# Decay-scaled queries and output sums in PSUM, the copy of v on ScalarE, and late gate rows in three parts, in a recurrent attention and expert kernel

## The edit

The decays exp(cum) of all chunks are written to a buffer in device memory and read back, broadcast over the 40 rows of each head; GpSimd multiplies the transposed queries by them ahead of their use. The two parts of the output then go to one PSUM bank (two banks alternate): the carried part starts the sum, the part within the chunk adds to it, and VectorE reads the sum from there. The transposed keys, the queries and the queries set out in blocks, with their zeros, come in one transfer per unit in place of five. ScalarE copies v, two units ahead. In chunk 0 nothing is carried, so those matmuls are left out. The gate rows of chunks 1 to 5 are made in three parts at the ends of units 0, 1 and 2, and their tables in unit 3. ScalarE fills the first gb and lb. TensorE's matmuls on the identity at the start go from 16 to 56, without the wait for the gate rows, and 8 more stand ahead of unit 0.

```diff
...
-def load_qk(eng, keep, q_d, k_d, c, b):
-    eng.dma_start(keep.ktk[b][:], k_d[bass.ds(c * B + b, 1), :, :].rearrange("u r n -> r (u n)")
+def load_qk(eng, keep, qk_d, c, b):
+    eng.dma_start(keep.qk[b][:], qk_d[bass.ds(c * B + b, 1), :, :].rearrange("u r n -> r (u n)")
                   .rearrange("r (g t) -> r g t", t=P)).then_inc(keep.qk_in[b], 16)
-    eng.dma_start(keep.qs[b][:], q_d[bass.ds(c * B + b, 1), :, :].rearrange("u r n -> r (u n)")
-                  .rearrange("r (g t) -> r g t", t=P)).then_inc(keep.qk_in[b], 16)
+def load_scale(eng, keep, ecum_d, c, b):
     for j in range(SG):
-        rows = slice(j * DH, (j + 1) * DH)
         ng = len(range(j, H, SG))
-        eng.dma_start(keep.qd[b][rows, j:(ng - 1) * SG + j + 1:SG, :], q_d[bass.ds(c * B + b, 1), rows, 0:ng * P]
-                      .rearrange("u r n -> r (u n)").rearrange("r (g t) -> r g t", t=P)).then_inc(keep.qk_in[b], 16)
+        eng.dma_start(keep.wq[b % 2][j * DH:(j + 1) * DH, 0:ng, :], ecum_d[b * H + j:(b + 1) * H:SG, bass.ds(c * P, P)]
+                      .rearrange("g (o t) -> o g t", o=1).to_broadcast([DH, ng, P])).then_inc(keep.wq_in[b % 2], 16)
...
-        p_y = m.ps("p_y", [P, 512])
-        p_i = m.ps("p_i", [P, 512])
+        p_y = [m.ps(f"p_y{j}", [P, 512]) for j in range(2)]
         p_u = m.ps("p_u", [P, 512])
         p_t = m.ps("p_t", [P, 512])
-        intra = p_y[:, 0:H * V1].rearrange("p (h v) -> p h v", v=V1)
-        inter = p_i[:, 0:H * V1].rearrange("p (h v) -> p h v", v=V1)
+        ysum = [p_y[j][:, 0:H * V1].rearrange("p (h v) -> p h v", v=V1) for j in range(2)]
...
-                    sp.wait_ge(inter_done, c * B + (b + 1))
-                    load_qk(sp, keep, q_d, k_d, c, b)
+                    load_qk(sp, keep, qk_d, c, b)
+                    sp.wait_ge(qs_done, c * B + (b + 1 - B))
+                    lone(sp)
+                    load_scale(sp, keep, ecum_d, c, b)
...
+            sp.wait_ge(exp_tab, 2)
+            sp.dma_start(ecum_d, ecum[:]).then_inc(ecum_out, 16)
             sp.wait_ge(rows_ready, 4)
+            sp.wait_ge(wq_cleared, 2)
+            sp.wait_ge(ecum_out, 16)
...
-                    nc.gpsimd.tensor_copy(v1[b][:, 0:H, 0:DH], kv[b][:, H:2 * H, :]).then_inc(v1_done, 1)
...
+                        pool.wait_ge(qk_in[b], c * 16 + 16)
+                        lone(pool)
+                        pool.wait_ge(keep.wq_in[b % 2], c * 96 + (b // 2 * 48 - 48))
+                        lone(pool)
+                        nc.gpsimd.tensor_tensor(qs[b], qs[b], keep.wq[b % 2][:], ALU.mult).then_inc(qs_done, 1)
...
+            def keep_v(c, b):
+                act.wait_ge(kv_in[b], c * 16 + 16)
+                act.wait_ge(intra_done, (c * B + b) * NG + NG)
+                nc.scalar.copy(v1[b][:, 0:H, 0:DH], kv[b][:, H:2 * H, :]).then_inc(v1_done, 1)
+            def load_gate(c, b):
...
+            def carry_exps():
+                act.wait_ge(rows_ready, 3)
+                nc.scalar.activation(ecum[:], cum[:], ACT.Exp).then_inc(exp_tab, 1)
...
+            act.wait_ge(decay_made, 14)
+            for h in range(H):
+                nc.scalar.activation(gb[0][:, h, :], late_of[:, 0, :], ACT.Identity, bias=head_of[:, h, :]).then_inc(gb_ready, 1)
+            nc.scalar.copy(keep.lb[0][:], key_of[:]).then_inc(gb_ready, 1)
...
-            gate_exps(0, slice(0, P))
+            key_exps(0, slice(0, P))
+            for b in range(2):
+                keep_v(0, b)
...
+                    keep_v(*(c, b + 2) if b < 2 else (c + 1, b - 2))
                     load(c + 1, b)
+                    if not first_chunk:
+                        load_gate(c + 1, b)
+                    elif b >= 2:
+                        if b == 2:
+                            act.wait_ge(rows_ready, 4)
+                        for n in ((0, 1, 2), (3,))[b - 2]:
+                            load_gate(c + 1, n)
...
-            def gate_rows(lo, hi):
+            def gate_rows(lo, hi, part):
                 cols, chunks = slice(lo, hi), (hi - lo) // P
-                gate(nc.vector.tensor_tensor(src[:, cols], src[:, cols], cum[:, cols], ALU.subtract))
-                gate(nc.vector.tensor_copy(keep.rows[2 * BH:3 * BH, cols], cum[:, cols]))
-                settled()
-                nc.vector.tensor_tensor(wlog[:, cols].rearrange("p (c t) -> p c t", t=P), src[:, cols].rearrange("p (c t) -> p c t", t=P),
-                                        cum[:, cols].rearrange("p (c t) -> p c t", t=P)[:, :, P - 1:P].to_broadcast([BH, chunks, P]),
-                                        ALU.add).then_inc(wlog_ready, 1)
-                gate(nc.vector.tensor_copy(keep.rows[0:BH, cols], src[:, cols]))
-                nc.vector.tensor_tensor(keep.rows[3 * BH:P, cols], cum[:, cols], keep.rows[2 * BH:3 * BH, cols].bitcast(F32), ALU.subtract).then_inc(rows_ready, 1)
-                settled()
-                nc.vector.tensor_tensor(keep.rows[BH:2 * BH, cols], src[:, cols], keep.rows[0:BH, cols].bitcast(F32), ALU.subtract).then_inc(rows_ready, 1)
-            def decay_fill():
-                dve.wait_ge(decay_made, 14)
-                nc.vector.tensor_tensor(gb[0][:], late_of[:].to_broadcast([P, H, P]), head_of[:].to_broadcast([P, H, P]), ALU.add).then_inc(gb_ready, 1)
-                nc.vector.tensor_copy(keep.lb[0][:], key_of[:]).then_inc(gb_ready, 1)
+                if part == 0:
+                    gate(nc.vector.tensor_tensor(keep.rows[2 * BH:3 * BH, cols], cum[:, cols], cum[:, cols], ALU.max))
+                    settled()
+                    nc.vector.tensor_tensor(keep.rows[3 * BH:P, cols], cum[:, cols], keep.rows[2 * BH:3 * BH, cols].bitcast(F32), ALU.subtract).then_inc(rows_ready, 1)
+                elif part == 1:
+                    gate(nc.vector.tensor_tensor(src[:, cols], src[:, cols], cum[:, cols], ALU.subtract))
+                    settled()
+                    nc.vector.tensor_tensor(wlog[:, cols].rearrange("p (c t) -> p c t", t=P), src[:, cols].rearrange("p (c t) -> p c t", t=P),
+                                            cum[:, cols].rearrange("p (c t) -> p c t", t=P)[:, :, P - 1:P].to_broadcast([BH, chunks, P]),
+                                            ALU.add).then_inc(wlog_ready, 1)
+                else:
+                    gate(nc.vector.tensor_tensor(keep.rows[0:BH, cols], src[:, cols], src[:, cols], ALU.max))
+                    settled()
+                    nc.vector.tensor_tensor(keep.rows[BH:2 * BH, cols], src[:, cols], keep.rows[0:BH, cols].bitcast(F32), ALU.subtract).then_inc(rows_ready, 1)
...
-                dve.wait_ge(inter_done, U + 5)
-                dve.wait_ge(ysum_done, U + 1)
-                nc.vector.tensor_tensor(tmp[:], inter, keep.tab[:, 0, bass.ds(c, 1), b * H:(b + 1) * H]
-                                        .rearrange("p c h -> p (c h)").rearrange("p (h o) -> p h o", o=1)
-                                        .to_broadcast([P, H, V1]), ALU.mult).then_inc(tmp_done, 1)
...
-                nc.vector.tensor_tensor(ysum[:], tmp[:], intra, ALU.add).then_inc(ysum_done, 1)
-                dve.wait_ge(ysum_done, U + 2)
-                nc.vector.tensor_scalar(den[:], ysum[:, :, DH:V1], -1.0, 1.0, ALU.mult, ALU.max).then_inc(den_done, 1)
-                nc.vector.tensor_tensor(xo[:], ysum[:, :, 0:DH],
+                y = ysum[b % 2]
+                nc.vector.tensor_scalar(den[:], y[:, :, DH:V1], -1.0, 1.0, ALU.mult, ALU.max).then_inc(den_done, 1)
+                nc.vector.tensor_tensor(xo[:], y[:, :, 0:DH],
...
+                if first_chunk and b < B - 1:
+                    gate_rows(P, S, b)
...
-            gate_rows(P, S)
...
-                pe.wait_ge(tmp_done, U + 1)
+                pe.wait_ge(y_read, U + 1)
+                pe.wait_ge(qs_done, U + (3 - B))
                 for g in range(NG):
                     w = HEADS[g]
-                    last = nc.tensor.matmul(inter[:, g * SG:g * SG + w, :], qs[b][0:w * DH, g, :], cst[b][0:w * DH, g, 0:w, :],
-                                            start=True, stop=True)
-                last.then_inc(inter_done, 1)
+                    nc.tensor.matmul(ysum[b % 2][:, g * SG:g * SG + w, :], qs[b][0:w * DH, g, :], cst[b][0:w * DH, g, 0:w, :],
+                                     start=(g == 0), stop=False)
...
-                    last = nc.tensor.matmul(intra[:, h, :], prb[j][:, hh, :], v1[b][:, h, :], start=True, stop=True)
+                    last = nc.tensor.matmul(ysum[b % 2][:, h, :], prb[j][:, hh, :], v1[b][:, h, :],
+                                            start=(first_chunk and h == 0), stop=(h == H - 1))
...
+                if not end and not (first_chunk and b < B - 1):
                     carried(*after(c, b))
...
-            pe.wait_ge(rows_ready, 1)
-            for _ in range(16):
-                nc.tensor.matmul(p_y[:, 0:P], keep.ident[:], keep.ident[:], start=True, stop=True)
+            warm(56)
             scores(0, 0, 0, 0)
             scores(0, 0, 1, 0)
```

(180 more changed lines are left out.)

5 lines of the change are left out of this document (removed).

## What the kernel has to compute

```python
# attention: B, H, S, D = 4, 8, 768, 40, float32
for t in range(S):
    m_new = np.maximum(f_gate[:, :, t] + m, i_gate[:, :, t])
    f_stab = np.exp(f_gate[:, :, t] + m - m_new)
    i_stab = np.exp(i_gate[:, :, t] - m_new)
    C = f_stab * C + i_stab * outer(v[t], k[t])      # per batch and head
    n = f_stab * n + i_stab * k[t]
    denom = np.maximum(np.abs(n . q[t]), 1.0)
    y[:, :, t] = sigmoid(o_gate[t]) * (C q[t]) / denom
# then, for the 3072 tokens of 320 values: top-1 of 8 experts (320 -> 1024 -> 320),
# weighted by the softmax and by sigmoid(x @ w_output_gate), and a gated layer
# out = (sigmoid(x @ w_gate) * (x @ w_val)) @ w_out     # 320 -> 1536 -> 320
```

## Baseline

| | |
|---|---|
| median of 3 runs | 896.03 us (890.5 to 902.22) |
| profiled execution, its own time | 888.97 us |
| its span | 886.7 us |

### Profiler output for the unedited kernel

How to read it: one execution, slowest core, us unless ns; L and a number is a source line. 1 busy time by engine, 2 the same in 40 slices (tenths; PEclk the granted TensorE clock), 3 DMA queues, 4 the chain that set the end, 5 groups by cost and what they waited for, 6 DMA issues and landing times.

```text
span 886.7 us, 16407 instructions
## 1 busy us (share of the span) xinstructions
PE 845.9 (95%) x4923; PEld 750.0 (85%) x4924; DVE 389.4 (44%) x790; ACT 276.7 (31%) x583; POOL 304.9 (34%) x298
## 2 busy tenths in 40 slices
PE   3999999977999999999998999999999999999996
PEld 3798888876889999899897888888888888888885
DVE  6678889887322322322334652232232232232222
ACT  4234444441233232332334442222222222222221
POOL 5424335433888888875010101101101101100101
PEclk9699999989999999999999999999999999999999
DMA  8546589708565666287211000000000000000000
GB/s 282 157 132 184 162 212 290 194 37 280 177 187 186 194 187 186 68 253 141 65 45 56 5 17 20 30 20 17 30 23 13 30 28 8 30 0 0 30 1 30
DMA packets 48050, 88.79 MB, mean 100 GB/s; under 512 B 6994, under 2 KB 35666, under 8 KB 47372
## 3 DMA queue, kind: packets, MB, share of 16 engines
q1 hardware_dynamic: 32571, 40.52, 16.2%
q0 software_dynamic: 11344, 40.30, 15.1%
q10 hardware_dynamic: 4096, 7.51, 2.8%
HBM read 69.84 MB, written 16.34 MB: 97 GB/s over the span
## 4 chain that ended last, share of the span: by engine, by line
PE 73%; DVE 1%; issue 1%; POOL 0%; ACT 0%; DMA 0%; POOLq 0%; SPq 0%; ACTq 0%; DVEq 0%
PE bank L1641 29%; PE bank L1583 11%; PE bank L1655 5%; PE bank L1657 5%; PE bank L1656 5%; PE bank L1600 4%; PE bank L1602 4%; PE bank L1601 4%; PE bank L1592 3%; PE bank L1584 2%; PE bank L1572 1%; PE bank L1628 1%; POOL out L1221 0%; DVE wt L146 0%; PE bank L1683 0%
## 5 line engine op out<-in xcount | busy, mean ns | idle before, releaser
L1641 PE MATMUL bank<-wt 128*128 (+1 forms) x1152 | 274.9, 391 | 1.8 <-DVE eh L1533 1.1
L1641 PEld LDWEIGHTS bank<-wt 128*128 128x128 f32 x1152 | 213.2, 188 | 43.6 <-DVE eh L1533 1.5
L1533 DVE TENSOR_TENSOR eh<-bank,sg 128x512 f32<-128x512 f32 x72 | 49.8, 692 | 214.8 <-PE bank L1641 193.1
L1215 POOL TENSOR_TENSOR yg<-yg,order 128x384 f32<-128x384 f32 x24 | 20.3, 869 | 217.3 <-DMA yg<-ys_sorted 217.2
L1583 PE MATMUL bank<-wt,exh 128*128 (+1 forms) x310 | 93.5, 399 | 1.5 <-DVE exl L1474 1.4
L135 POOL TENSOR_TENSOR wt<-raw,wt 128x2048 f32 (+2 forms) x21 | 89.0, 4240 | 5.0 <-POOL wt L127 3.7
L1655 PE MATMUL bank<-wt,ehh 128*128 128x320 f32 x288 | 90.0, 312 | 0.6 <-DVE ehl L1535 0.6
L1372 ACT CAST ehh<-eh 128x512 fp32r<-128x512 f32 x72 | 44.6, 619 | 143.0 <-DVE eh L1533 143.0
L1657 PE MATMUL bank<-wt,ehl 128*128 128x320 f32 x288 | 89.0, 309 | 0.0
L1656 PE MATMUL bank<-wt,ehh 128*128 128x320 f32 x288 | 88.9, 309 | 0.0
L1490 DVE TENSOR_TENSOR ehl<-bank,ehh 128x512 fp32r<-128x512 f32 x62 | 40.0, 686 | 109.4 <-ACT ehh L1335 109.4
(11 more groups left out here) (252 smaller groups left out, 1395.1 us busy)
## 6 DMA issues: line engine op xcount, KB each, us to landing
raw<-in_w POOLq DMA_DIRECT2D x7, 1280.0 KB, 12.1
raw<-in_w POOLq DMA_DIRECT2D x7, 1024.0 KB, 7.1
kv<-in_kv ACTq DMA_DIRECT2D x20, 320.0 KB, 4.4
yg<-ys_sorted SPq DMA_DIRECT2D x24, 192.0 KB, 2.9
ktk<-in_k SPq DMA_DIRECT2D x24, 180.0 KB
qs<-in_q SPq DMA_DIRECT2D x24, 180.0 KB
wt<-in_w POOLq DMA_DIRECT2D x16, 256.0 KB, 3.9
xin<-xs_sorted SPq DMA_DIRECT2D x21, 192.0 KB, 2.4
```

Source lines behind the costliest of these rows:

```text
L1533: nc.vector.tensor_tensor(gt[f % 2], p_v[:], sg[f % 2][:], ALU.mult).then_inc(gt_done, 1)
L1641: last = nc.tensor.matmul(to[:], w, x, start=(i == 0), stop=(i == len(pairs) - 1))
```

## Measured

Slower: a run takes 5.6% more time than it did.

The changed kernel takes 950.92 us (median; 940.71 to 963.4), against 893.26 us for the kernel before beside it: the ratio is 1.056 (1.044 to 1.068), about 50 us slower.

The account below looks back on a forecast made before the run. The prediction took TensorE to bound attention's 24 serial units, with gains only where it waits. It summed 8 + 2 + 3 - 5 to about 9 us, so 887 us, 876 to 896 in 8 of 10.

Parts of the forecast that it names:

- 1 us for the larger transfers: In the steady units, the larger transfers were to cost 1 us in all, set against the gains.
- other side: Every unit: decays' broadcast and wider query blocks late, 1 us in each of 20 units, about 907 us; chance 0.05.
- The late gate rows, 4 us given back: Rows of chunks 1 to 5 complete near 42 us, unit 3 wanting chunk 1's at about 43 us: 4 us lost.
- 8 us from the start: Units 0 and 1 near 6.5 us each, through spread gate rows and no carried groups in chunk 0: about 8 us.
- 2 us from the earlier first rows: At the start, the first gate rows' transfer leaves 2 to 3 us earlier than 11.03 us; counted as 2 us.
- 3 us from VectorE: Steady units: VectorE loses 490 and 485 ns a unit; TensorE's waits for its products return some 3 us.
- The sum: Whole kernel: 8 + 2 + 3 - 5, given as about 9 us saved, so 887 us.

## Afterwards

### Why the prediction was wrong

**The main cause** is the traffic that the change puts on SyncE's queue, and the order in which it is issued. With query blocks fetched without their zeros and a decay buffer for each batch, and all else of the change kept, the kernel took 1.009 times the time before (0.999 to 1.020) in place of 1.056 (1.044 to 1.068): some 42 of 50 us. Below, "the transfers mended" means this kernel. With the late gate rows made early on top of that the ratio was 1.011 (1.005 to 1.018), so about 1% stays. Fetching the blocks without zeros alone gave back some 29 us (1.056 to 1.024); putting the one wide transfer with its zeros into the old kernel, and nothing else, cost 16 us (1.018); cutting the broadcast of the decays to one row gave back 19 us (1.035). These shares overlap and are not to be added. Busy DMA engines alone do not cost the time: with the transfers mended their share from 135 to 180 us was 1.03, against 1.04 in the changed kernel, and units 16 to 23 took 45.9 us, against 80. What the mending changed is how much stands on the queue in front of the small rows and the next queries, and how early those are issued.

**Step by step.**

- *"1 us for the larger transfers."* This is the term that failed. The prediction set aside late transfers as its other side, at 1 us in each of 20 units or 907 us, and gave any loss over 2% a chance of 0.05. The warning was in the profile: the DMA engines were already 0.87 busy from 135 to 180 us, and a unit now fetches 540 KB more, 380 KB in the wide transfer (540 of blocks with zeros in place of 160) and 160 KB of decays. The transfers cost neither 1 us in all nor 1 us in each unit. From unit 5 to 16 the pace held, at 6.7 us a unit. The loss came in two places. At the start, small gate rows stood behind 900 KB. After unit 16, with the first expert's weights on the queue from 143.96 us on, units 16 to 23 took 80 us in place of 48, and 71.4 us in a shorter execution of the kernel with the late rows made early and wide transfers kept. How the second loss divides between the weights and SyncE's wait (below) was not tested.
- *A wait costs its length* (not said, but its sum has no other price for one). It costs more. At unit 1 TensorE waited 4.38 us, and its clock stood at 0.50 from about 30 to 84 us, over a second wait of 3.50 us. In such a stretch a unit takes 11 us in place of 6.4 to 6.7. The prediction saw the clock fall in the old kernel, at 0.66 from 25 to 45 us, and credited the change with removing that, without pricing what a new wait would do. The Trainium skill, "TensorE: Matmul & The Clock Gate", section "HAM oscillation — how this bites in real kernels", tells of matmuls that run at half clock after waits for DMA; the trace agrees on the fall, with a granted clock of 0.50 when TensorE starts again at 31.28 us.
- *Transfers start when they used to.* They do not. A transfer of decays waits for GpSimd's product two units back, and the next unit's queries are issued behind it on the same queue: SyncE stood 55.0 us in that wait. With the blocks fetched without zeros, a gap of 15 us was left between units 18 and 19; a decay buffer for each batch, which removes the wait, closed it (6.9 us), and the ratio went from 1.024 (1.016 to 1.032) to 1.009 (0.999 to 1.020).
- *The late gate rows, 4 us given back.* The prediction had them complete near 42 us; they were complete at 58.7 us, and SyncE issues the second chunk's transfers only after them. The step from unit 3 to 4 grew to 17 us. Yet rows made early alone left the time as it was (1.057). With the transfers mended, early rows took a wait of 4.5 us for the queries of unit 4 away and moved that unit by 1.7 us.
- *8 us from the start.* Not had. The prediction wanted units 0 and 1 near 6.5 us each; in the changed kernel they took 11.2 us each. With the transfers mended unit 0 took 5.4 us, so this part of the idea works, but unit 1 took 11.1 us: TensorE waited 2.5 us for gate rows, its clock fell to 0.50, and unit 5 began 8 us later than before. With early rows besides, no later wait is seen up to 66 us, and the clock still stood at 0.50 from 40 to 60 us, so why TensorE stays cold that long was not settled.
- *2 us from the earlier first rows.* They left 3 us earlier, at 7.96 us, but TensorE's first decays, which wait for them, began at 20.41 us, against 19.54, and the values of unit 0 at 24.28 us, against 23.86.
- *3 us from VectorE.* VectorE lost the work, 31.56 us busy from 90 to 135 us against 38.16, and the waits for its products went, but units 5 to 16 took 73.9 us against 73.7. With the transfers mended it was 73.8 us, so this was not hidden by them; units 16 to 23 then took 45.9 us against 48.0, which is 2 of the 3 us at most.
- *The sum.* 8 + 2 + 3 - 5 is 8, not 9; this slip decides nothing.

**What stands behind attention.** Up to 17 us of the profiled loss fall after the experts begin. There TensorE stood 14.19 us, because VectorE's operations on 24 columns ran beside GpSimd's on 2048 and 2560. First a row of before, then rows of after:

```profile
221.44 0.18 DVE L1470 TENSOR_TENSOR pay<-sum_exp,chosen_gate 128x24 f32<-128x24 f32 x1
```

```profile
291.07 5.57 POOL L135 TENSOR_TENSOR wt<-raw,wt 128x2560 f32 x1 [0.27 <-POOL wt L127]
...
291.46 5.22 DVE L1496 TENSOR_TENSOR pay<-sum_exp,chosen_gate 128x24 f32<-128x24 f32 x1
...
298.08 0.63 PE L1626 MATMUL bank<-wt,ehh 128*128 x1 [14.19 <-issue]
```

The same small operation takes 0.18 us alone and 5.22 us beside GpSimd. Before, VectorE was done with this group at 221.6 us and GpSimd began at 222.9; after, the group fell into GpSimd's work. With the transfers mended the stall was still 8.9 us, about half of the 18.1 us by which that kernel's span is longer than before, and no run tried to move it. With the wide transfer alone in the old kernel it was 0.4 us, so it comes with another part of the change; which one is open. The Trainium skill, "SBUF — State Buffer", section "SBUF: two separate sides", says that the port pair of the two engines is an exclusive lock held for a whole instruction; the rows agree.

### What to carry to other kernels

Before one wide transfer replaces several narrow ones, add up the bytes per step against the busy share of the DMA engines in the busiest stretch: zeros that a buffer could keep are paid for in every step, and the small transfers queued behind them pay too. A share near 1 is a reason to look, not yet a loss: here it cost nothing once the wide transfer and the wait in the queue were gone. When a new buffer makes the issuing queue wait for a consumer, look at what is issued behind it, since that loses its lead as well. Price a wait of TensorE by the half clock that may follow it, not by its length.

### What the runs showed of the hardware that was not expected

TensorE can stay at half clock for a long time while the trace shows it busy. The same stretch of before and of after (columns as in the windows above):

```profile
50.00:60.00 10.00, 10.00 (x78) 9.20 (x77) 7.02 (x18) 3.10 (x9) 2.13 (x3) 1.00 0.49 140
```

```profile
50.00:60.00 10.00, 10.00 (x37) 8.15 (x36) 5.33 (x12) 2.97 (x7) 0.00 (x0) 0.50 0.09 26
```

Both are busy for all 10 us, at 78 matmuls against 37, and DMA is nearly idle in the second: this stretch is lost to the clock alone. In the old kernel, where TensorE waited 1.45 us for VectorE, the clock fell at 29.5 us and came back after about 13 us, at 43 us; in the changed one it stayed down from about 30 to 84 us.

A transfer's landing depends on what shares the 16 engines: the 900 KB took 13.2 us beside the broadcast decays, in pieces of 512 bytes, and 7.1 us with the broadcast cut to one row. The broadcast is not the whole reason, since the same transfer took 10.9 us in the old kernel, which reads no decays back. kv, on ScalarE's queue, went from 4.4 to 10.2 us through traffic on SyncE's. The Trainium skill, "DMA: Bandwidth & Descriptors", section "Issuing engines are not separate DMA queues", says that transfers of all engines run on the same 16 DMA engines and interleave; kv's landing agrees.
